# Moving the decay products, the q-k product and part of the weight splitting from GpSimd to VectorE in a fused attention and MLP kernel

## The diff under test

GpSimd keeps only the constants. The seven decay products of a chunk (`joins`), the product of q and k (`own_scores`), and the subtraction that makes the low half of the late pieces are VectorE's. In the list of steps both products of the next chunk stand in step 8; in the prologue `t` stands after `n4`, and `g` after the last rotation, `d0`. The second-layer halves of pieces 0 to 3 are loaded in the middle of the first phase.

```diff
           7: ["k4", "q5", "m5"],
-          8: ["k5", "q6", "+n4", "+u0", "+u1"],
+          8: ["k5", "q6", "+n4", "+t", "+g", "+u0", "+u1"],
...
-POOL_AT = {5: ["+d"], 9: ["+t"]}
...
                     if not moe and j == SL // 2:
                         for i in range(RA):
                             load_a(0, i)
+                            load_b(0, i)
...
-                        load_b(G, j)
+                        if has_before(G) or j >= RB:
+                            load_b(G, j)
...
-            for what in ("d", "t"):
-                attend(0, 0, what)
-            phases(pool, phase)
...
+            def joins(n, c):
+
+                dve.wait_ge(n_vec, n * 7 + 7)
+                for l in range(LV):
+                    t = T[l][:, c % 2].rearrange("p (j two) -> p j two", two=2)
+                    dve.wait_ge(t_step, n * LV + l)
+                    dve.tensor_tensor(T[l + 1][:, c % 2], t[:, :, 0], t[:, :, 1], ALU.mult).then_inc(t_step, 1)
+
+            def own_scores(n, b, c):
+
+                dve.wait_ge(in_ld[c % 2], landed(b, c))
+                if n:
+                    dve.wait_ge(sc_done, (n - 1) * 8 + 1)
+                q, k = (ins[:, c % 2, i].rearrange("p a b -> p (a b)") for i in (0, 1))
+                dve.tensor_tensor(qk[:], q, k, ALU.mult).then_inc(qk_prod, 1)
...
                     for what in steps:
                         attend(att[0], att[1] * CT + j // SLC, what)
+                    if moe and piece_at(moe, j - 1) is not None:
+                        split_low(piece_at(moe, j - 1))
...
+            def split_low(j):
+
+                dve.wait_ge(w_hi, j + 1)
+                dve.tensor_tensor(halves_of(j)[:, :, 1], raw(j),
+                                   halves_of(j)[:, :, 0].bitcast(F32), ALU.subtract).then_inc(w_lo, 1)
...
-            for what in ("n1", "n2", "n3", "u0", "u1", "u2", "u3", "u4", "u5", "n4",
-                         "d6", "d5", "d4", "d3", "d2", "d1", "d0", "w", "m0", "k0", "q0"):
+            for what in ("n1", "n2", "n3", "u0", "u1", "u2", "u3", "u4", "u5", "n4", "t",
+                         "d6", "d5", "d4", "d3", "d2", "d1", "d0", "g", "w", "m0", "k0", "q0"):
                 attend(0, 0, what)
```

More of the change, by code:

```diff
@@ L778, in attend @@
                     level_k(n, c, int(what[1]))
+                elif what == "g":
+                    own_scores(n, b, c)
+                elif what == "t":
+                    joins(n, c)
                 elif what[0] == "u":
```

## What the kernel has to compute

```python
for t in range(S):                       # S = 768, 4 batches x 8 heads, D = 48
    new_re = ar * S_re - ai * S_im       # ar, ai: decays, normalised in magnitude
    new_im = ar * S_im + ai * S_re
    S_re, S_im = new_re + outer(k[t], v[t]), new_im
    y[t] = q[t] @ S_re
x = y, as 3072 tokens x 384
for e in range(4):                       # w1[e]: 384x1024, w2[e]: 1024x384
    out += p[:, e:e+1] * (relu(x @ w1[e]) @ w2[e])
h = out @ w_in                           # 384x2048
return maximum(0.01 * h, h) @ w_out      # 2048x384
```

## Baseline

| what | value |
|---|---|
| time, median of three | 1695.69 us |
| profiled execution, its own time | 1699.31 us |
| its span | 1697.6 us |
| PE busy | 1621.6 us (96%) |
| DVE busy | 1121.8 us (66%) |
| ACT busy | 776.3 us (46%) |
| POOL busy | 163.4 us (10%) |
| stretch 400 to 800 us: PE, DVE, POOL busy | 394.3, 281.7, 32.8 us |
| stretch 50 to 100 us: PE, DVE, ACT busy | 40.6, 42.8, 34.6 us |
| granted TensorE clock, 50 to 100 us and 400 to 800 us | 0.83 and 1.00 |

### Profiler output for the unedited kernel

How to read it: one execution, slowest core, us unless ns; L and a number is a source line. 1 busy time by engine, 2 the same in 40 slices (tenths; PEclk the granted TensorE clock), 3 DMA queues, 4 the chain that set the end, 5 groups by cost and what they waited for, 6 DMA issues and landing times.

```text
span 1697.6 us, 48663 instructions
## 1 busy us (share of the span) xinstructions
PE 1621.6 (96%) x20022; PEld 1531.9 (90%) x20022; DVE 1121.8 (66%) x2376; ACT 776.3 (46%) x1556; POOL 163.4 (10%) x230
## 2 busy tenths in 40 slices
PE   4788999999999999999999999999999999999999
PEld 3566898899999999999999999999999999999998
DVE  7888778668677577677677686676775685632221
ACT  5776454544444544534535444444444445332222
POOL 2111332001001001011011010010010010000000
PEclk8889999999999999999999999999999999999999
DMA  8898998667757866767767767678677777578876
GB/s 291 273 326 282 391 332 321 220 219 221 245 176 223 265 207 194 241 205 240 241 172 249 222 214 242 190 222 256 199 223 231 212 218 227 162 216 263 253 217 206
DMA packets 176218, 403.52 MB, mean 238 GB/s; under 512 B 31616, under 2 KB 65408, under 8 KB 176000
## 3 DMA queue, kind: packets, MB, share of 16 engines
q1 hardware_dynamic: 176000, 400.42, 73.8%
HBM read 357.88 MB, written 42.47 MB: 236 GB/s over the span
## 4 chain that ended last, share of the span: by engine, by line
PE 77%; DVE 3%; issue 1%; DMA 1%; ACT 0%; DVEq 0%; ACTq 0%
PE ops L1022 32%; PE hps L1008 32%; PE sc L904 8%; PE yps L931 3%; DVE n_mw L651 1%; DMA wb<-split 1%; PE sc L980 1%; PE sc L917 1%; PE ops L1053 1%; PE yps L957 0%; PE yps L966 0%; DVE U L654 0%; DVE hid L868 0%; DVE U L655 0%; DVE turn L654 0%
## 5 line engine op out<-in xcount | busy, mean ns | idle before, releaser
L1022 PE MATMUL ops<-wb,hid 128*128 128x384 f32 x3456 | 669.3, 340 | 5.0 <-DVE acc L819 2.3
L1022 PEld LDWEIGHTS ops<-wb,hid 128*128 128x128 f32 x3456 | 594.8, 188 | 13.3 <-issue 5.0
L1008 PE MATMUL hps<-xt,wa 128*128 128x384 f32 x2304 | 445.6, 337 | 6.5 <-DMA wa<-split 3.5
L1008 PEld LDWEIGHTS hps<-xt,wa 128*128 128x128 f32 x2304 | 402.7, 188 | 8.6 <-DMA wa<-split 3.6
L868 DVE TENSOR_TENSOR hid<-act_t,hid 128x384 fp32r<-128x384 f32 x384 | 219.2, 571 | 249.0 <-ACT act_t L568 171.7
L568 ACT ACTIVATE hid<-hps 128x384 fp32r<-128x384 f32 x256 | 125.8, 492 | 472.5 <-PE hps L1008 472.5
L904 PEld LDWEIGHTS sc<-qx,K 64*64 64x64 f32 x9984 | 172.3, 142 | 69.2 <-issue 68.9
L1008 PE MATMUL hps<-x2t,wa 128*128 128x384 f32 x1152 | 217.9, 336 | 11.7 <-issue 11.7
L904 PE MATMUL sc<-qx,K 64*64 64x32 f32 (+1 forms) x9984 | 191.0, 226 | 23.8 <-issue 17.5
L1008 PEld LDWEIGHTS hps<-x2t,wa 128*128 128x128 f32 x1152 | 200.3, 188 | 13.7 <-issue 13.3
L708 DVE TENSOR_TENSOR Q<-Q,T 128x512 f32<-128x512 f32 x168 | 115.8, 689 | 131.4 <-ACT qx L477 127.3
(11 more groups left out here) (108 smaller groups left out, 1313.6 us busy)
## 6 DMA issues: line engine op xcount, KB each, us to landing
wa<-split SPq DMA_DIRECT2D x384, 384.0 KB, 3.9
wb<-split SPq DMA_DIRECT2D x384, 384.0 KB, 3.8
split<-w_split SPq DMA_DIRECT2D x33, 768.0 KB, 6.2
ins<-heads_in SPq DMA_DIRECT2D x48, 512.0 KB, 6.6
split<-hid SPq DMA_DIRECT2D x15, 768.0 KB, 5.4
w_raw<-w SPq DMA_DIRECT2D x34, 192.0 KB, 5.4
act_t<-w SPq DMA_DIRECT2D x30, 192.0 KB, 5.7
vd<-values SPq DMA_DIRECT2D x24, 192.0 KB, 3.8
```

Of the source, the lines that this page charges most:

```text
L1008: mm = pe.matmul(hps[:, j % 2, 0:TB], w[:, a, k], x[:, c, k], start=(k + a + c == 0), stop=(k == KT_ - 1 and a == 1))
L1022: mm = pe.matmul(ops[:, t, 0:DM], hid[:, j % RH, a, t * C:(t + 1) * C], wb[:, j % RB, c], start=first and a + c == 0, stop=last and a == 1)
```

## Timing with the edit

New time over old: 1.0391, so slower.

| | before | after |
|---|---|---|
| median | 1696.82 us (1695.06 to 1700.41, 4 runs) | 1764.29 us (1759.88 to 1766.35, 4 runs) |
| ratio, 95% interval | | 1.0391 [1.0364, 1.0419] |
| span of the profiled execution | 1697.6 us | 1758.1 us |
| PE busy, DVE busy | 1621.6, 1121.8 us | 1637.8, 1135.8 us |
| POOL busy | 163.4 us | 7.5 us |

The change costs 67.5 us, or 3.9%; the forecast was 11.6 us. The kernel did the same number of instructions. VectorE's busy time grew by only 14.0 us, while its share of the longer span fell from 66% to 65%. So the averages point to nothing; the waits and the order in time have to be read.

A forecast was written before the change was run, and what follows sets the result against it. TensorE was taken to bound the MLP phases (busy 394.3 of 400 us), with only the prologue's delay on the path: 1695.7 + 11.6 = 1707.3 us, predicted as 1707 us, range 1700 to 1715 us.

The forecast's parts named there:

- the prologue: Before the first scores: TensorE's first product waits for the moved q-k product, so they start at 43.7 instead of 32.15 us.
- the first phase moves as a whole: First phase: a chain across all engines, so the 11.6 us delay of the first scores carries through in full.
- The way named to a time that is not slower: First phase and first MLP phase recover the delay: about 1694 us; chances: faster by over 0.2% 0.07, within 0.2% 0.06.
- none of it is on TensorE's path: Steps and late pieces: VectorE's added work and saved collisions do not delay TensorE; VectorE has about 118 us free.
- the two nearly cancel: Steps and late pieces: VectorE's added work (per chunk 0.69 us product, 1.6 us joins) about equals time lost beside GpSimd.
- The early second-layer loads: Start of the first MLP phase: loading these weights sooner brings nothing, as TensorE has no wait on them there.

## Looking back

### Why the prediction was wrong

The prediction said slower, by 11.6 us to 1707 us with a range of 1700 to 1715 us. It went the right way and missed the size by a factor of about six: 1764.29 us against 1696.82 us before, 67.5 us. The main cause is one that it had put at nothing: the moved products stand in VectorE's list ahead of an instruction that TensorE waits for, and moving them behind it brought 61.6 us back.

**What was right: the prologue.** It reasoned that TensorE's first product waits for q times k, that the six weight subtractions and ScalarE's low halves follow it and need 12.5 us, and that the first scores would therefore start at 43.7 us. They started at 43.78 us. The hit to 0.1 us is partly luck: the q-k product ended at 28.87 us and not at 29.1 us, and the subtractions and low halves took 13.05 us (30.08 to 43.13 us) and not 12.5 us. With the q-k product of the first chunk put early on VectorE, and nothing else mended, the kernel took 1749.63 us, about 14 us less by the ratios to the kernel before. The claim that the first phase moves as a whole holds: the delay was not recovered. The 14 us, uncertain by some 8 us, do not contradict the 11.6 us. The way named to a time that is not slower, that the first phases recover it, did not come.

**The step that failed: "none of it is on TensorE's path".** This was read from averages: TensorE busy 394.3 of 400 us, VectorE with 118 us free in the same stretch. But VectorE works through a fixed list, and the free time was not where the new work was put. In step 8 the joins and the q-k product stand ahead of the merge of the sixth scores, for which TensorE's seventh scores wait. In the kernel before that merge ended at 924.43 us and TensorE came to it at 924.52 us, and from a merge to the scores it takes 0.10 us even when TensorE is idle: nothing to spare. The change made the way from the instruction that writes the chunk's decays to the merge 1.96 us longer (6.74 against 4.78 us), and TensorE waited 1.99 us, in nearly every chunk: 34.1 us in 18 waits after 400 us, against 1.2 us in 2 before. A list of waits after 400 us shows only waits that already are; a list without slack leaves no mark in it and has to be read from the timeline.

The trace of the kernel before did show it in the phase of the first block. There the subtraction of a late piece ran on GpSimd in the same stretch as the joins, VectorE's sums beside them took longer (1.94 us for one that takes 0.42 us), and the seventh scores waited twice, 1.57 us each:

```profile
192.87 0.68 DVE L644 SCALAR_TENSOR_TENSOR T<-n_s,n_g 128x512 f32<-128x512 f32 x1
...
193.46 2.92 POOL L429 TENSOR_TENSOR w_split<-w_raw,w_split 128x768 fp32r<-128x768 f32 x1 [6.89 <-ACT w_split L577]
...
194.73 1.94 DVE L654 TENSOR_TENSOR turn<-n_mw 128x256 f32<-128x256 f32 x1
...
199.20 0.43 DVE L738 COPY_PREDICATED A<-masks,sc 128x256 f32<-128x256 int32 x1
...
199.73 0.47 PE L904 MATMUL sc<-qx,K 64*64 64x64 f32 x17 [1.57 <-issue]
```

The way was 6.33 us there. Four cases lie on one line: a way of 4.78 us and no wait (before), 6.14 us and 1.39 us (the joins alone ahead of the merge), 6.33 us and 1.57 us (here), 6.74 us and 1.99 us (after). In these chunks the wait is the way less 4.75 us, whatever made the way longer.

**The main cause, shown.** With the q-k product and the joins moved behind the merge (to steps 10 and 14 of the list), and all the work still on VectorE, the kernel took 1702.85 us: 61.6 us of the 67.5 us came back. With the first chunk's q-k product early in the prologue as well (both mends) it took 1686.72 us, 0.9935 [0.9914, 0.9956] of the kernel before. So the slowdown is entirely the place of the two products in VectorE's lists; in the steps about 62 us and in the prologue about 14 us, less some 11 us by which the kernel with both mends is under the kernel before. Taking only the q-k product from ahead of the merge cut each wait from 1.99 to 1.39 us, by the 0.60 us that it occupies, which ties the wait to that work and not to the load of the engine.

**The step "the two nearly cancel" was about right as a total and wrong in place.** The prediction set the moved work against the time that VectorE loses beside GpSimd. The moved work on VectorE is 39.4 us of joins, 16.6 us of q-k products and 14.4 us of late pieces (957 ns each), 70.4 us. Counted like this, instruction by instruction with overlaps in full, the total of VectorE grew by 18.0 us only, so the rest of its list ran about 52 us shorter with GpSimd silent. Two pairs of lines have 31 us of that (us busy, mean ns), in the kernel before

```profile
L654 DVE TENSOR_TENSOR turn<-n_mw 128x256 f32<-128x256 f32 x24 | 19.4, 809 | 0.8
L654 DVE TENSOR_TENSOR U<-n_mw 128x128 f32<-128x128 f32 x24 | 21.3, 886 | 0.8
```

and in the kernel after:

```profile
L611 DVE TENSOR_TENSOR turn<-n_mw 128x256 f32<-128x256 f32 x24 | 10.2, 425 | 0.8
L611 DVE TENSOR_TENSOR U<-n_mw 128x128 f32<-128x128 f32 x24 | 9.5, 397 | 0.8
```

The other line of each pair (L655, then L612) went from 627 to 418 ns and from 619 to 401 ns. The Trainium skill, "SBUF — State Buffer", section "Who interferes with whom", says that a VectorE instruction with two SBUF inputs contends with a GpSimd instruction that reads SBUF. The trace agrees: these sums have two SBUF inputs, and one that started at 933.29 us beside GpSimd's q-k product (933.28 us, 1.28 us long) took 1.52 us instead of 0.40 us. But most of the saving is not where the work was put. Between the new work and the merge the way is 0.52 us shorter (3.65 us from 957.86 to 961.51 us, against 4.17 us from 919.83 to 924.00 us); the new work there takes 2.37 us (955.49 to 957.86 us).

**What was not in the prediction at all: the clock.** Right behind 8 of the 17 waits of 2 us after 400 us the granted clock fell to the lower level. In the kernel after that is 27.3 us at 1.2 GHz in the profiled execution, whose span was the shortest of four and whose mean clock was the highest (0.976 against 0.971 to 0.973). In the kernel with only the joins ahead of the merge, with 17 waits of 1.39 us, there was no fall, and it was 27.7 us faster where the shorter waits alone explain 13 us. That a longer wait brings the fall is shown only so far as these two kernels and the one with the early q-k product (9 falls) go; no run changed the clock alone. In one chunk without a fall the way from one seventh scores to the next grew by 1.98 us (66.37 against 64.39 us before the change), in a like chunk with one by 3.55 us (67.90 against 64.35 us). The Trainium skill, "TensorE: Matmul & The Clock Gate", section "Terms", puts the penalty at the throttled time times one minus the granted share; by that the 8 stretches cost an estimated 13.7 us, and those two chunks agree with it (8 times 1.57 us is 12.6 us). The whole stretch gives less: from the seventh scores at 421.75 us to those at 1573.33 us are 1151.6 us, in the kernel with only the joins ahead 1134.2 us, and of the 17.4 us between them 16 waits, each 0.60 us shorter, are 9.6 us, so about 8 us are left for the falls.

**The rest.** The early second-layer loads were forecast to bring nothing. No run took them back alone, and the kernel with both mends has all three side effects at once: no GpSimd beside VectorE, the late pieces on VectorE and the early loads. Which of them makes the 11 us below the kernel before was not tried. Of the 8.3 us between the two profiled spans, the two waits of 1.57 us named above, which are gone, may be 3.1 us. What the trace of that kernel shows is that the first MLP matmul starts at 154.8 us instead of 157.2 us, that the second layer of the first block starts at 300.1 us instead of 304.4 us, and that the stretch from there to the end is 4 us shorter.

### What to carry to other kernels

An engine with 30% free time takes more work for nothing only where its list has slack: find, ahead of the place where the work is to go, the next instruction that the bound engine waits for, and compare its end with the time at which that engine arrives. Here a list without slack met 2 us of work, once per chunk. Look at the phases in which the list is already longer, too: there the wait may stand in the trace before the change, as here twice. Put moved work behind that instruction; the same work there, with the q-k product early in the prologue, turned 67.5 us lost into 11 us won. In a prologue too, work that opens another engine's list goes first.

### What the runs showed of the hardware that was not expected

Of 17 waits of TensorE of 1.99 us after 400 us, 8 were followed by the lower granted clock (at one of them 0.60 in the mean over 4 us, nine matmuls in 3.13 us); of 17 waits of 1.39 us none was (1.83 us for the same nine). Five placements of the same arithmetic on VectorE gave 1686.72, 1702.85, 1737.0, 1749.63 and 1764.29 us. VectorE lost much time beside GpSimd: GpSimd had 155.9 us of work more than its constants (163.4 less 7.5 us), and with it gone the rest of VectorE's list ran about 52 us shorter, a third of it.
